# Attention block and two feed-forward layers on one core: x tiles loaded singly, early score groups and a store reordered

**Trace summary.** How to read it: one execution, slowest core, us unless ns; L and a number is a source line. 1 busy time by engine, 2 the same in 40 slices (tenths; PEclk the granted TensorE clock), 3 DMA queues, 4 the chain that set the end, 5 groups by cost and what they waited for, 6 DMA issues and landing times.

```text
span 961.7 us, 14111 instructions
## 1 busy us (share of the span) xinstructions
PE 943.5 (98%) x4524; PEld 772.2 (80%) x4524; DVE 783.0 (81%) x784; ACT 792.4 (82%) x884; POOL 522.2 (54%) x276
## 2 busy tenths in 40 slices
PE   7999999999999999999999999999999999999996
PEld 5667888888888888888888888888888888888885
DVE  5787888888888788888888788888788888888775
ACT  4368888888888888888888888888888888888885
POOL 0546565555555555555555555555555555555564
PEclk9999999999999999999999999999999999999999
DMA  9300001001001001001001001001001001000000
GB/s 336 109 0 12 12 13 23 12 12 22 11 11 22 12 11 22 11 11 22 11 11 22 11 11 22 10 12 22 10 12 22 8 14 22 8 15 16 1 12 16
DMA packets 73835, 23.24 MB, mean 24 GB/s; under 512 B 58048, under 2 KB 69456, under 8 KB 73552
## 3 DMA queue, kind: packets, MB, share of 16 engines
q1 hardware_dynamic: 73728, 22.87, 9.4%
q10 hardware_dynamic: 80, 0.02, 0.0%
HBM read 10.61 MB, written 6.39 MB: 18 GB/s over the span
## 4 chain that ended last, share of the span: by engine, by line
PE 93%; DVE 3%; ACT 2%; issue 1%; POOL 1%; DMA 1%; SPq 0%; DVEq 0%; ACTq 0%
PE y_ps L409 18%; PE y_ps L404 18%; PE y_ps L405 18%; PE u_ps L404 9%; PE u_ps L409 9%; PE u_ps L405 9%; PE t_ps L579 9%; DVE relu_lo L924 1%; PE u_ps L434 1%; PE u_ps L422 1%; PE y_ps L480 1%; DMA x_nat<-in_x 1%; PE y_ps L599 1%; PE t_ps L422 0%; ACT angle L704 0%
## 5 line engine op out<-in xcount | busy, mean ns | idle before, releaser
L1062 POOL TENSOR_TENSOR gate_lo<-gate,gate_hi 128x1024 fp32r<-128x1024 f32 (+1 forms) x199 | 468.3, 2353 | 386.6 <-ACT gate_hi L730 386.6
L949 DVE SCALAR_TENSOR_TENSOR gate<-u_ps,angle 128x1024 f32<-128x1024 f32 (+1 forms) x197 | 237.9, 1208 | 84.5 <-ACT angle L704 84.4
L710 ACT ACTIVATE turns<-u_ps 128x1024 int32<-128x1024 f32 (+1 forms) x198 | 200.4, 1012 | 123.6 <-PE u_ps L409 122.3
L907 DVE SCALAR_TENSOR_TENSOR angle<-turns,u_ps 128x1024 f32<-128x1024 int32 (+1 forms) x198 | 236.9, 1196 | 62.5 <-ACT turns L710 60.5
L924 DVE SCALAR_TENSOR_TENSOR relu_lo<-t_ps,relu_hi 128x1024 fp32r<-128x1024 f32 (+1 forms) x195 | 231.8, 1189 | 1.8 <-ACT relu_hi L716 1.7
L704 ACT ACTIVATE angle<-angle 128x1024 f32<-128x1024 f32 (+1 forms) x200 | 207.4, 1037 | 1.0 <-DVE angle L907 0.8
L730 ACT ACTIVATE gate_hi<-gate 128x1024 fp32r<-128x1024 f32 (+1 forms) x199 | 207.0, 1040 | 1.2 <-DVE gate L949 1.1
L716 ACT ACTIVATE relu_hi<-t_ps 128x1024 fp32r<-128x1024 f32 (+1 forms) x195 | 194.6, 998 | 2.6 <-PE t_ps L579 2.5
L404 PE MATMUL y_ps<-relu_hi,wo_hi 128*128 128x512 f32 (+1 forms) x402 | 154.4, 385 | 0.0
L404 PE MATMUL y_ps<-gate_hi,wo_hi 128*128 128x512 f32 (+1 forms) x398 | 153.3, 386 | 0.9 <-DVE out_stage L897 0.9
L405 PE MATMUL y_ps<-relu_hi,wo_lo 128*128 128x512 f32 (+1 forms) x402 | 154.0, 384 | 0.0
(11 more groups left out here) (146 smaller groups left out, 762.4 us busy)
## 6 DMA issues: line engine op xcount, KB each, us to landing
out<-out_stage SPq DMA_DIRECT2D x96, 64.0 KB, 2.2
x_nat<-in_x SPq DMA_DIRECT2D x11, 512.0 KB, 8.7
a_t<-a_turned SPq DMA_DIRECT2D x352, 16.0 KB, 1.8
wi<-in_moe_w_in SPq DMA_DIRECT2D x2, 1024.0 KB, 14.7
x_nat<-in_x SPq DMA_DIRECT2D x2, 256.0 KB, 2.8
a_t<-a_turned SPq DMA_DIRECT2D x12, 8.0 KB, 1.8
x_nat<-in_x SPq DMA_DIRECT2D x1, 96.0 KB, 10.8
out<-out_stage SPq DMA_DIRECT2D x4, 24.0 KB, 1.9
```

The lines of the kernel that those rows point to most:

```text
L710: act.activation(turns[:, c.ring, :, 0:c.width()], u_banks(c), ACT.Identity, bias=0.25).then_inc(turns_set, 1)
L907: dve.scalar_tensor_tensor(out=angle[:, c.ring, :, 0:wide], in0=turns[:, c.ring, :, 0:wide], scalar=0.25, in1=u_banks(c), op0=ALU.subtract ...
L949: dve.scalar_tensor_tensor(out=gate_of(e), in0=u_banks(e), scalar=TWO_PI, in1=angle[:, e.ring, :, 0:e.width()], op0=ALU.mult, op1=ALU.mult ...
L1062: pool.tensor_tensor(lo[:, 0:n], gate_of(g)[:, 0:n], hi[:, 0:n], ALU.subtract).then_inc(gate_lo_set, 1)
```

**Old kernel.**

| | before |
|---|---|
| time, median of 3 runs | 963.91 us (963.62 to 964.06) |
| profiled execution, its time | 963.45 us |
| its span | 961.7 us |
| PE busy | 943.5 us (98%) |
| PE weight loads busy | 772.2 us (80%) |
| VectorE busy | 783.0 us (81%) |
| ScalarE busy | 792.4 us (82%) |
| GpSimd busy | 522.2 us (54%) |

**Task.**

```python
def mab(q, kv):                       # B = 1, N = 12480, m = 32, C = 128
    s = scale * (q @ kv.transpose(0, 2, 1))
    s = s - s.max(-1, keepdims=True)
    a = np.exp(s)
    a /= a.sum(-1, keepdims=True) + 1e-09
    return a @ kv
h = mab(I, x)                         # 32 inducing points over all tokens
x1 = mab(x, h)                        # tokens over the 32 rows of h
g1 = x1 @ w_in;  g1 = np.maximum(g1, 0.0) + alpha * np.minimum(g1, 0.0)
x2 = g1 @ w_out                       # d_ff = 2048
g2 = x2 @ w_in2; g2 = g2 * np.cos(g2)
out = g2 @ w_out2
```

**Patch.** Tiles 0 to 5 of x come in a transfer each, where only tiles 0 and 1 did. TensorE makes six products of a constant tile first, and the transpose of alpha comes after the x tiles 0 and 1. The first quarter of the linear gain moves from before the sums for h to behind them, and the later quarters move down in the same manner. The score groups 2 to 5 are worked one step later, group 6 too. In step 10 ScalarE makes relu ahead of turns and VectorE relu's low part ahead of the angle. The store of tile 22 is made in the last tile's step 3, ahead of the gate, and no more at the head of its step 4.

```diff
-    FILL = {0: 2, 1: 3, 2: 4, 3: 5, 5: 6, NP: 7}
+    FILL = {1: 2, 2: 3, 3: 4, 4: 5, 6: 6, NP: 7}
+    ALONE = 6
...
-            return 0 if t == 0 else 1 if t == 1 else NF // 2 + 1 if t == NF else t // 2 + 1
+            return t if t < ALONE else ALONE + (t - ALONE) // 2
...
-            for t in range(2):
+            for t in range(ALONE):
                 sp.dma_start(x_nat[:, t * J:(t + 1) * J, :].rearrange("p j c -> p (j c)"), x_tok[:, t, :]
                              ).then_inc(x_in[t], 16)
-            for t in range(2, NF, 2):
+            for t in range(ALONE, NF, 2):
...
+            pe.wait_ge(const_set, 1)
+            for _ in range(6):
+                pe.matmul(y2_ps[:, 0:128], ones[:], ones[:], start=True, stop=True)
             pe.wait_ge(const_set, 3)
             pe.wait_ge(ind_in, 16)
             pe.transpose(y1_ps[:, 0:M], ind[:], ident[0:M, 0:M]).then_inc(ind_tr, 1)
-            pe.wait_ge(alpha_in, 16)
-            pe.transpose(y2_ps[:, 0:FB], alpha_rows[:], ident[0:FB, 0:FB]).then_inc(alpha_tr, 1)
...
                 x_transposes(t)
+                if t == 1:
+                    pe.wait_ge(alpha_in, 16)
+                    pe.transpose(y2_ps[:, 0:FB], alpha_rows[:], ident[0:FB, 0:FB]).then_inc(alpha_tr, 1)
...
             w_in_transposes(3)
-            linear_gain(0, QB)
...
-            linear_gain(QB, QB + 2)
+            linear_gain(0, 2)
             pe.wait_ge(h_blocks_set, 1)
             pe.matmul(u_ps[:, 2, 0:M], h_blocks[:], sel[:, 0], start=True, stop=True).then_inc(h_mm, 1)
-            linear_gain(QB + 2, 2 * QB)
+            linear_gain(2, QB)
...
             transpose_a(0)
-            linear_gain(2 * QB, 3 * QB)
+            linear_gain(QB, 2 * QB)
...
-                        pe.wait_ge(hw_lo_set, p // 2 + 1)
+                        pe.wait_ge(hw_lo_set, 2 if p == 1 else p // 2 + 1)
...
                 if s == 0:
+                    linear_gain(2 * QB, 3 * QB)
                     linear_gain(3 * QB, FB)
+                if s == 4:
+                    pe.wait_ge(lin_lo_set, 1)
+                    transpose_a(1)
                 if s in FILL and s != NP:
                     second_scores(FILL[s])
                 if s == 2:
                     linear_part()
-                if s == 4:
-                    pe.wait_ge(lin_lo_set, 1)
-                    transpose_a(1)
...
# ScalarE
-                if c.exists():
+                if c.exists() and s != LAG_C:
+                    make_turns()
...
                     act.activation(relu_hi[:, a.ring, :, 0:a.width()], t_banks(a), ACT.Relu).then_inc(relu_hi_set, 1)
+                if s == LAG_C:
+                    make_turns()
...
# VectorE
+                narrow = isinstance(I, int) and 2 * I + q == NT - 1
...
-                    if p == (6 if drain >= NP else 4) and o.exists():
+                    if p == (3 if narrow else 6 if drain >= NP else 4) and o.exists():
...
-                if drain < 0:
+                if drain < 0 and not narrow:
                     store()
-                if c.exists():
+                if c.exists() and s != LAG_C:
+                    make_angle()
...
+                if s == LAG_C:
+                    make_angle()
                 y1_lower()
...
                     if s == 2:
+                        head_hi(1)
                         dve.wait_ge(lin_hi_set, 1)
...
+                    if s == 4:
+                        head_copy(1)
                     if s in FILL:
                         turn_scores(FILL[s])
                         second_max(FILL[s])
-                    if s == 2:
-                        head_hi(1)
-                    if s == 5:
-                        head_copy(1)
+                if narrow:
+                    store()
...
# GpSimd
-                    if s in FILL:
-                        second_sub(FILL[s])
                     if s == 1:
                         head_weights(1)
                     if s == 2:
                         head_lo(1)
+                    if s in FILL:
+                        second_sub(FILL[s])
```

More of the change, by code:

```diff
@@ L140, in attention_and_two_ffns @@
         y2_ps = ctx.enter_context(nc.psum_tensor("y2_ps", [128, 512], F32))
-        x_in = [sem(f"x_in{i}") for i in range(NF // 2 + 2)]
+        x_in = [sem(f"x_in{i}") for i in range(ALONE + (NF - ALONE) // 2 + 1)]
         ind_in, alpha_in, wi1_in, wo1_in, wi2_in, wo2_in = (
@@ L704, in sine, with make_turns @@
                         act.activation(an, an, ACT.Sin, scale=-TWO_PI).then_inc(sine_set, 1)
+                s = step_number(I, q, p)
                 c = At(I, q, p, LAG_C)
-                if c.exists():
+                a = At(I, q, p, 0)
+                def make_turns():
                     act.wait_ge(u_mm, c.pairs(1))
@@ L711, in step @@
                                    ).then_inc(turns_set, 1)
-                a = At(I, q, p, 0)
+                if c.exists() and s != LAG_C:
+                    make_turns()
                 if a.exists():
@@ L732, in step @@
                     sine()
-                s = step_number(I, q, p)
                 if s is not None:
@@ L899, in store, with make_angle @@
                                       ).then_inc(stage_set, 1)
-                if drain < 0:
-                    store()
-                if c.exists():
+                def make_angle():
                     dve.wait_ge(turns_set, c.pairs(1))
```

**Estimate beforehand.** The long loop was taken as bound by TensorE and untouched, so only head, fill and last tiles could give time. 1.2 + 0.5 + 0.7 + 0.9 + 0.7 = 4.0 us took 963.9 to 959.9 us, range 957.3 to 962.4.

**Outcome.** New time over old: 1.0015, so close to no change.

| | before | after |
|---|---|---|
| time, median of 22 runs each | 964.55 us (963.28 to 965.48) | 965.80 us (964.12 to 968.67) |
| profiled execution, its time | 963.45 us | 966.07 us |
| its span | 961.7 us | 964.1 us |
| PE busy | 943.5 us | 946.6 us |

The ratio after to before is 1.0015, with a 95% interval of 1.0009 to 1.0022: 1.4 us slower, where 4.0 us faster was forecast. The profiled run of the kernel before lies 1.1 us under its median and that of the kernel after 0.3 us over, so the two traces stand 2.4 us apart, more than the kernels do.

A forecast was written before the change was run, and what follows sets the result against it.

The forecast's parts named there:

- five gains: x transposes 1.2, linear gain 0.5, score groups 0.7, step 10 0.9 and store 0.7 us, together 4.0 us.
- Score groups one step down: In the fill, one group fewer in step 0 takes a row maximum off VectorE's chain between relu parts: 0.7 us.
- Step 10: In step 10 the turns no longer stand ahead of relu and its low part, which release TensorE: 0.9 us.
- Linear gain ahead of the sums: First quarter, 1.13 us ahead of the sums for h, goes into later waits; exponentials partly pace the sums: 0.5 us.
- x transposes: In the head, tile 2 alone lands earlier and dummy products bring TensorE's faster pace sooner: 1.2 us taken.
- Store: In the last tiles, most of the output product's 0.9 us wait for the store goes: 0.7 us.
- The forecast's strongest way to the other side: Two gain quarters in step 0, row maxima holding up steps 8 and 9: fill ends 3 us later, about 964.5.

The follow-up runs named there:

- the six experiments: Changed kernel with group 6 back 963.64 us, step 10 undone 964.70, both 962.34, filler products 964.67; from both: last weights held 960.48, groups 2 to 5 up 962.80.

**Why the prediction was wrong.**

The change made the kernel 1.4 us slower (ratio 1.0015, 1.0009 to 1.0022), where 4.0 us faster was forecast as a sum of five gains. **The main cause is the place of one score group**: group 6, worked in step 6 and no longer in step 5. With that group alone put back, the kernel took 963.64 us, 2.2 us better by the ratios to before (0.9992 against 1.0015). The second cause is the new order in step 10: with that alone undone it took 964.70 us, 1.6 us better. With both undone it took 962.34 us, 2.4 us faster than before.

**Score groups one step down (forecast 0.7 us gained).** The forecast counted the row maximum that leaves step 0 and did not follow any group through its four engines. A group goes TensorE, VectorE (turn, maximum), GpSimd (subtraction), ScalarE (exponential), and ScalarE takes that exponential in program order ahead of its relu of two steps on. Group 6's subtraction ended at 67.17 us, ScalarE sat 2.05 us for it, and step 8's relu began at 68.26 us though its input was there at 65.94. The last product into y, the first feed-forward layer's output, had ended at 67.95 us. But ScalarE makes y's high part behind that relu (69.16 us), and VectorE makes y's low part behind relu's low part (70.44 us). Step 9's first product into y waits for y's low part, and TensorE idled 1.88 us for it. For groups 2 to 5 the runs agree with the forecast: in the kernel with the two losses undone, those four put back up made the way from step 0 to step 9 0.6 us longer.

**The clock (not in the forecast).** After that idle stretch the granted TensorE clock read 0.50, which is the 1.2 GHz level of 2.4, for about 3 us, and 512-column products stood at a pace of 0.43 us where 0.23 is usual. That it was the idle stretch, and what it cost, was shown by filling it: with seven products whose results nobody reads, the next real product started no earlier (71.49 against 71.17 us), the clock stayed at 1.00, and the step after it was 1.49 us shorter; the kernel took 964.67 us, 1.6 us better by the ratios and 1.1 by the medians. The Trainium skill, "TensorE: Matmul & The Clock Gate", Part 1, says that the half-rate state is the default and that activity releases the throttle; by the clock beside the idle stretch and beside the filler the traces agree. So this stall of TensorE cost its length and 1.49 us more.

**Step 10 (forecast 0.9 us gained: relu ahead of the turns).** The step that failed was to count only the wait that the new order takes away. It does go: step 11's first product came 1.11 us nearer (from 2.49 us late to 1.38). But ScalarE now stood idle until relu's input came at 76.4 us, though the turns' input was there at about 75.9, and the turns began at 77.32. Turns, angle, sine and gate form one chain, and the gate of step 10 frees the bank of the third u product, the second layer's input product of step 12: TensorE waited 1.36 us for the gate and 0.54 us more for relu's low part, so step 12's first product was 3.46 us late. With the group put back and the new order left in, the gate's wait was still 1.46 us, so it is this order's own.

**Linear gain ahead of the sums (forecast 0.5 us).** The failed step was to take the first quarter's 1.13 us in the chain of waits, or half of it, for time that its move would free: it filled a wait. Without it TensorE waits 1.38 us for VectorE's turned exponentials, and the sums begin 5.03 us after the head's last score product where it was 5.11, so 0.08 us was there.

**x transposes (forecast 1.2 us).** At the end of the head 0.43 us was there, but in the traces of the six experiments, whose kernels share this head, its last score product began between 23.42 and 24.16 us, against 24.16 before, so the gain lies between nothing and 0.7. With the dummy products the faster pace began at 6.2 us and no more at 8.5 (no run takes them out alone). But the alpha transpose, moved behind the tiles, put VectorE's alpha work and four reductions (6.34 to 7.66 us) ahead of an x copy, and TensorE waited 0.69 us for it.

**Where both were lost: a stop in the sums (not in the forecast).** The sums for h began earlier (28.76 us, before 29.27), stopped at 33 us, and went on at 34.43 us, before 34.38. The forecast had put the pace of the sums down to the exponentials; in the trace their last turn ends at 32.2 us, and the stop has no releaser. It is tied to the weights' transfers: with the last of them (1 MB) held until the sums were done, in the kernel with both losses undone, the stop went, and the kernel took 960.48 us, 1.4 us better by the ratios (0.9960, 0.9947 to 0.9973). The likeliest reading is that TensorE's own instructions wait behind the weights on the DMA engines. A packet of 16 KB on a DMA queue of kind "instruction" passes 2.6 to 2.7 us before the sums go on in all seven traces with the stop (at 31.8 us in the changed kernel), and with the transfer held it passed at 29.5 us. The Trainium skill, "Runtime: NRT & Kernel Launch", Instruction fetch mechanics, says that each sequencer fetches its next block of instructions over a DMA queue and that this is mostly hidden. That the DMA load decides is shown by this run; which engine the instruction packets belong to is not, so the last link is inferred, and if it holds, "mostly hidden" did not hold under a full DMA load.

**Store (forecast 0.7 us gained).** Right: the wait of 0.9 us for it is gone from TensorE. The lag that the changed kernel carries through the loop is 3.50 us up to that place and 2.37 us right behind it, so 1.1 us came back there; no run puts the store alone back.

The forecast's strongest way to the other side, 964.5 us, named the right part, groups held up near steps 8 and 9. It saw the cause in VectorE's row maxima, where ScalarE's wait for GpSimd's subtraction was the cause, and a slower kernel was given a chance of 0.06. The change as a whole is not bad at its root: without its two losses it is 2.4 us faster than before by the measured times, and 3.9 us (0.9960) when the last weights also wait for the sums. Of the 2.4 us the traces locate 1.3, most of it at the store; the profiled run of the kernel before lies 1.1 us under its median, and where its longer runs spend that time no trace shows.

**What to carry to other kernels.**

When work is moved a step in a software pipeline, follow it through every engine to the in-order instruction that sits behind its last part, and compare that instruction's new time with the time its other input is ready. When two instructions change places, price both chains: the one that comes earlier by the wait it ends, the one that comes later by the buffer that it frees and who waits for that. A piece on the chain of waits may only fill a wait: before pricing its removal, look for what else would then be waited for. Time gained ahead of a stop is kept only if the stop moves too: look for the first later instruction that starts at the same time in both traces.

**What the runs showed of the hardware.**

An idle stretch of 1.88 us on TensorE was followed by a granted clock of 0.50, down from 1.00, for about 3 us; filled with products it stayed at 1.00. In another trace a wait of 1.46 us, at another place, left the clock at 1.00. With the DMA engines full of weights (share 0.98 to 1.05, about 290 to 340 GB/s) until about 32 us, TensorE then stopped in a run of small products with no data to wait for, 0.78 us in the kernel before and 1.19 to 1.53 us in the changed ones, and went on 2.6 to 2.7 us after a packet of an instruction queue. With the DMA engines nearly empty (0.09 and 0.00) it did not stop.
